# Zero matmuls in the first two passes of a fused attention and MLP kernel, with another order of factors, loads and weight splits

## The chip, the cores and the metric

The kernel runs on one core of a Trainium2 chip. The metric is the device time of one execution in microseconds (us), the median of several runs; lower is better. Besides the runs there is one profiled execution, of which the rows are read.

## What is computed

Attention with a compressive memory over 4 batches, 8 heads, 576 positions and head size 64, then two MLPs of 512 to 2048 to 512 over the 2304 tokens. Cut to what matters:

```python
scores = where(causal, -1e9, q @ k.T / 8)            # per batch and head
local = softmax(scores) @ v                          # sums + 1e-9
q_p = where(q > 0, q, exp(q) - 1) + 1                # phi
mem_out = (q_p @ M_prev) / (q_p @ z_prev + 1e-6)
g = sigmoid(beta)                                    # per head
x = g * mem_out + (1 - g) * local                    # -> [2304, 512]
h = x @ w_in;  x = piecewise(h) @ w_out              # first MLP: 0, (h+1)^2/4, or h
h = x @ w_in2; out = max(0.01 * h, h) @ w_out2       # second MLP
```

## The kernel before

**Passes.** Two heads make a pair; 16 pairs, each in a short and a long part of the queries, make 32 passes (SLOTS). The code runs them as a pipeline of stages n: `stage(n)` gives front = n (scores, row maxima, exponentials, phi, memory product), back = n - 1 (transposes, values, factors sent and spread) and last = n - 2 (x scaled, summed, split). The first eight passes (PLAIN) use plain fp32 products; later ones split each operand into a high and a low fp32r part. So do both MLPs: high by high, low by high and high by low (lines 607 to 609 for the hidden layer, 629 to 631 for the output).

**Opening.** The first six stages (OPENING) have an order of their own on each queue (`opening(n)` on the sync queue SP, ScalarE, VectorE and GpSimd). From stage 6 on every stage has eight slots k, and the products of the first MLP are put between the slots of the attention on TensorE; unit U is two hidden tiles of 128 over a chunk of 256 tokens. The first products (`hidden`, line 583) stand in slots 6 and 7 of stage 5 on TensorE, the first outputs (`output`, line 612) in slot 4 of stage 6. In the first two stages (passes 0 and 1) TensorE has scores, memory product, transposes and values alone, with waits between.

**Factors.** The norms of the memory product lie along columns; two small DMAs (`cut_norms`, lines 341 and 342) bring them to rows of `rn`, beside the sums of the exponentials. `factors` on VectorE (lines 938, 940, 942) adds a tiny number, inverts and multiplies with the gates; it signals `rn_gated`. TensorE turns the sums (line 563), ScalarE copies them out (line 696), SP sends norms and sums to DRAM (lines 349, 355), and `spread_factors` (line 365) reads them back, spread over the partitions. Then `scale_memory` and `finish` (lines 1141 to 1149 on GpSimd, 1017 to 1023 on VectorE in stage 5) make x, and `split_slot` splits it (line 820 high on ScalarE, line 1052 low on VectorE).

**Loads.** In the opening SP loads the raw rows (q, k, memory) of pass n + 2 behind the spread of stage n, then the values of pass n + 1. Weights of the first MLP come in units of two hidden tiles: `load_first(u)` (w_in) and `load_second(u)` (w_out), 512 KB each, are issued from ScalarE's queue for u = 0, 1, 2, the rest from SP. `load_second(1)` is issued at the end of ScalarE's stage 3.

**Weight splits.** The high part is copied on ScalarE (lines 799, 804 for two tiles at once, 809 and 812 for one), the low part of w_in on GpSimd (lines 1192, 1197), that of w_out on VectorE (lines 1042, 1047). The dictionary `WEIGHTS_AT` says behind which slot (n, k) weight tile 4 to 15 is split, for all three engines alike: before at (6, 3), (6, 5), (6, 7), (7, 1), (7, 3), (7, 5), (7, 7), (8, 1), (8, 3), (8, 5), (8, 7), (9, 1).

**Other names used.** Line 480 is the scores, 905 the row maxima, 662 the exponentials with their sums, 951, 713 and 956 the three steps of phi, 516 the memory product, 678 its copy out, 531 the transposes of the weights of attention, 683 and 911 their copies for the first and the second head, 544 the values. An engine works its queue strictly in order, and waits are written by hand on counters.

Of the kernel before, what the change touches and what calls it, by code (L numbers as in the profile page):

```python
# [10 lines left out]
P = 128  # L11
# [87 lines left out]
G0 = 50  # L99
# [6 lines left out]
OTHER_BANKS = 6  # L106


WEIGHTS_AT = {((G0 + 1 + 2 * i) // 8, (G0 + 1 + 2 * i) % 8): 4 + i for i in range(12)}

LOAD_WEIGHTS_AT = {(6, 1): 3, (6, 5): 4, (7, 1): 5, (7, 5): 6, (8, 1): 7}

# [38 lines left out]
def build(nc, short, long, vv, beta, wa1, wb1, wa2, wb2, out):  # L151
# [5 lines left out]
    with ExitStack() as ctx:  # L157
# [156 lines left out]
        def _(sp):  # L314
# [21 lines left out]
            def cut_norms(n):  # L336

                w = QL[part(n)] // D
                sp.wait_ge(mem_out, n + 1)
                after(sp, rn_sum, n)  # L340
                sp.dma_start(rn[0:D, 6:6 + w], mem_place(n)[D:D + 1, 0, 0:w * D].rearrange("o (p i) -> o p i", p=D)).then_inc(n_cut, 16)
                sp.dma_start(rn[0:D, 11:11 + w], mem_place(n)[0:1, 1, 0:w * D].rearrange("o (p i) -> o p i", p=D)).then_inc(n_cut, 16)
# [56 lines left out]
            def opening(n):  # L399
                front, back, last = stage(n)  # L400
                if back is not None:
                    send_sums(back)
                cut_norms(front)
                if back is not None:
                    spread_factors(back)
                load_qkm(front + 2)
                load_v(front + 1)
                if last is not None:
                    store_tail(last)
                send_norms(front)  # L410
# [60 lines left out]
        def _(pe):  # L471
# [76 lines left out]
            def values(b):  # L548
                pe.wait_ge(v_lo, split_before(b + 1))
                for h in range(2):  # L550
# [6 lines left out]
                                             start=(j == 0 and pt is PTh), stop=(j == len(blocks) - 1 and pt is PTl))  # L557
                    last.then_inc(pv_done, 1)

            def turn_sums(b):  # L560

                pe.wait_ge(rn_gated, b + 1)
                pe.transpose(At[0:6, 0, 512 - P:512], rnr[:, 0:6], ident[:, :]).then_inc(rt_done, 1)

            def slot(n, k):
                front, back, _ = stage(n)
                if k == 0 and front is not None:
                    scores(front)
                if k == 2:
                    if front is not None:  # L570
                        after(pe, pt_lo, weights_before(front - 1))
                        if front >= OTHER_BANKS:
                            pe.wait_ge(max_done, tiles_before(front) + NT[part(front)])
                    if back is not None:
                        turn_sums(back)
                    if front is not None:
                        memory(front)
                if k in (3, 4) and back is not None:
                    transposes(back, k - 3, n)
                if k == 5 and back is not None:  # L580
                    plain_values(back) if back < PLAIN else values(back)
# [30 lines left out]
            def output(U, a):  # L612
# [25 lines left out]
                if a == 1:  # L638
                    last.then_inc(y_done, 1)

            pe.wait_ge(consts_ready, 2)
            for g in range(G_END):
                slot(g // 8, g % 8)
# [11 lines left out]
        def _(sc):  # L655
# [101 lines left out]
            def opening(n):  # L757
                front, back, last = stage(n)
                if n == 1:
                    split_first(0)  # L760
                    split_second(0)
                if n == 0:
                    exps(front, 0)
                memory_out(front)
                if back is not None:
                    sums_out(back)
                    plain_weights(back)
                if n > 0:
                    exps(front, 0)
                if n == OPENING - 1:  # L770
                    split_first(1)
                    split_slot(last)
                    load_first(2)
                    load_second(2)
                if n > 0:
                    phi_exponent(front + 1)
                exps(front, 1)
                if n == 0:
                    phi_exponent(front + 1)
                if last is not None and n < OPENING - 1:  # L780
                    split_slot(last)
                if n == 2:
                    load_first(1)
                if n == 3:
                    load_second(1)
                if n == OPENING - 1:
                    split_second(1)

# [110 lines left out]
        def _(ve):  # L899
# [86 lines left out]
            def opening(n):  # L986
                front, back, last = stage(n)
                row_max(front, 0)
                row_max(front, 1)
                if n == 0:  # L990
                    lay_gates()
                if n == 1:
                    split_second(0)
                if n == OPENING - 1:
                    finish(last)
                if back is not None:
                    plain_weights(back)
                if n == OPENING - 1:
                    split_slot(last)
                least_q(front + 1)  # L1000
                phi_sum(front + 1)
                if back is not None:
                    plain_sum(back)
                factors(front)
                if last is not None and n < OPENING - 1:
                    split_slot(last)
                if n == OPENING - 1:
                    split_second(1)
# [110 lines left out]
        def _(gp):  # L1119
# [31 lines left out]
            def slot(n, k):  # L1151
                front, back, last = stage(n)
                coming = n + 1 if n + 1 < SLOTS else None
                if k == 0 and last is not None:
                    if n == OPENING:
                        gp.wait_ge(wa_lo, 4)
                        scale_memory(last)
                    finish(last)
                if k == 0 and back is not None and back >= PLAIN:
                    v_low(back)  # L1160
                split_next = coming is not None and coming >= PLAIN
                if k == 4 and split_next:
                    k_low(coming)
                if k == 6 and split_next:
                    f_low(coming)
                if k == 7 and back is not None:
                    if split_next:
                        gp.wait_ge(f_lo, split_before(coming + 1))
                    else:
                        gp.wait_ge(g_lo, (8 * n + 6 - G0) // 4 + 1)  # L1170
                    scale_memory(back)

            def opening(n):
                front, back, last = stage(n)
                if n == 1:
                    split_first(0)
                if last is not None and n < OPENING - 1:
                    if last == 0:
                        gp.wait_ge(wa_lo, 2)
                    else:  # L1180
                        gp.wait_ge(x_done, last)
                    scale_memory(last)
                    finish(last)
                if n == OPENING - 1:

                    gp.wait_ge(x_lo, last + 1)
                    split_first(1)
# [75 lines left out]
```

## Time and profile before

| | us |
|---|---|
| median of 3 runs | 1042.03 (1041.58 to 1043.38) |
| profiled execution | 1044.11 |
| its span, first to last instruction | 1042.3 |
| TensorE busy in the span | 1019.0 (98%) |
| VectorE, ScalarE, GpSimd busy | 424.9, 531.2, 426.6 |
| mean granted TensorE clock | 0.995 |

The page gives the busy time of each engine, the waits, and the timeline of instructions. Matmuls overlap, so that a busy TensorE isn't always at its peak. PE is TensorE, DVE VectorE, ACT ScalarE, POOL GpSimd; SPq and ACTq are the queues that issue DMAs. L942 is line 942 of the kernel.

### The profile page before, as it was taken

The numbers are of one execution on the slowest core, as the hardware profiler recorded it, in microseconds if no ns is written. First come the engines' busy times: TensorE is split into PE (matmuls) and PEld (weight loads), VectorE is DVE, ScalarE is ACT, GpSimd is POOL, SyncE is SP. The second block draws the span as 40 slices with busy tenths as digits, with TensorE's granted clock in tenths as the row PEclk, the third lists the DMA queues.
The fourth block names the chain that finished last, engine by engine and source line by source line (L and its number), as shares of the span: only waits on it lengthen the run. The fifth ranks groups of instructions, "written<-read, shape, count | busy, mean of one in ns | idle before, by whom it ended". The sixth has DMA issues, their size and how long they took to land.

```text
span 1042.3 us, 18210 instructions
## 1 busy us (share of the span) xinstructions
PE 1019.0 (98%) x7008; PEld 921.3 (88%) x7008; DVE 424.9 (41%) x1082; ACT 531.2 (51%) x1153; POOL 426.6 (41%) x380
## 2 busy tenths in 40 slices
PE   6799999999999999999999999999999999999997
PEld 4589999999999999999999999888888888888896
DVE  6667656655555555555531237211121221211111
ACT  5578777767676766767643457222222222322221
POOL 2367746465546445464432258322222222222221
PEclk9899999999999999999999999999999999999999
DMA  5565222322322322232201056000100100100010
GB/s 137 156 176 178 51 85 63 79 63 69 88 58 61 84 66 69 75 63 64 68 19 42 21 182 220 4 21 1 61 21 1 61 21 1 39 22 0 1 42 20
DMA packets 81638, 66.44 MB, mean 64 GB/s; under 512 B 52816, under 2 KB 71184, under 8 KB 81552
## 3 DMA queue, kind: packets, MB, share of 16 engines
q1 hardware_dynamic: 80688, 62.14, 22.0%
q10 hardware_dynamic: 864, 3.15, 1.0%
q8 instruction: 55, 0.90, 0.4%
q14 instruction: 31, 0.25, 0.1%
HBM read 54.53 MB, written 10.66 MB: 63 GB/s over the span
## 4 chain that ended last, share of the span: by engine, by line
PE 89%; issue 2%; ACT 2%; DMA 2%; DVE 2%; POOL 1%; SPq 0%; POOLq 0%; DVEq 0%; ACTq 0%
PE Hp L607 13%; PE Hp L609 12%; PE Hp L608 12%; PE Yp L629 7%; PE Yp L630 6%; PE Yp L631 6%; PE At L635 6%; PE At L637 6%; PE At L636 6%; PE At L556 5%; PE At L531 4%; PE At L480 4%; PE At L516 2%; ACT prob L662 1%; DMA Rh_raw<-short 1%
## 5 line engine op out<-in xcount | busy, mean ns | idle before, releaser
L1202 POOL TENSOR_TENSOR Gl<-Gl_raw,Gh 128x512 fp32r<-128x512 f32 x144 | 192.3, 1336 | 429.9 <-ACT Gh L850 429.7
L607 PE MATMUL Hp<-Xh,WAh 128*128 128x256 f32 (+1 forms) x704 | 217.7, 309 | 1.1 <-POOL WAl L1197 1.1
L608 PE MATMUL Hp<-Xl,WAh 128*128 128x256 f32 (+1 forms) x704 | 212.6, 302 | 0.0
L609 PE MATMUL Hp<-Xh,WAl 128*128 128x256 f32 (+1 forms) x704 | 212.6, 302 | 0.0
L1068 DVE TENSOR_TENSOR Gl_raw<-Hp,Gl_raw 128x512 f32<-128x512 f32 x72 | 49.8, 691 | 296.9 <-ACT Gl_raw L842 296.9
L629 PE MATMUL Yp<-Gh,WBh 128*128 128x256 f32 x576 | 169.8, 295 | 0.1
L630 PE MATMUL Yp<-Gl,WBh 128*128 128x256 f32 x576 | 162.6, 282 | 0.0
L631 PE MATMUL Yp<-Gh,WBl 128*128 128x256 f32 x576 | 162.5, 282 | 0.0
L842 ACT ACTIVATE Gl_raw<-Hp 128x512 f32<-128x512 f32 x72 | 43.1, 598 | 229.7 <-PE Hp L609 229.7
L607 PEld LDWEIGHTS Hp<-Xh,WAh 128*128 128x128 f32 x704 | 134.1, 190 | 10.4 <-issue 1.9
L850 ACT ACTIVATE Gh<-Gl_raw 128x512 fp32r<-128x512 f32 x144 | 91.0, 632 | 100.1 <-DVE Gl_raw L1068 52.2
L608 PEld LDWEIGHTS Hp<-Xl,WAh 128*128 128x128 f32 x704 | 134.3, 191 | 5.0
L609 PEld LDWEIGHTS Hp<-Xh,WAl 128*128 128x128 f32 x704 | 134.2, 191 | 5.0
L629 PEld LDWEIGHTS Yp<-Gh,WBh 128*128 128x128 f32 x576 | 109.8, 191 | 5.5 <-issue 4.7
L630 PEld LDWEIGHTS Yp<-Gl,WBh 128*128 128x128 f32 x576 | 110.0, 191 | 0.0
L631 PEld LDWEIGHTS Yp<-Gh,WBl 128*128 128x128 f32 x576 | 109.8, 191 | 0.0
L662 ACT ACTIVATE prob<-prob,negmax 128x320 f32<-128x320 f32 (+2 forms) x160 | 87.8, 550 | 28.0 <-DVE negmax L905 28.0
L635 PE MATMUL At<-WBh,Gh 128*128 128x512 f32 x256 | 99.6, 389 | 0.0
L636 PE MATMUL At<-WBl,Gh 128*128 128x512 f32 x256 | 99.6, 389 | 0.0
L637 PE MATMUL At<-WBh,Gl 128*128 128x512 f32 x256 | 99.6, 389 | 0.0
L1070 DVE SCALAR_TENSOR_TENSOR Gl_raw<-Gl_raw,Hp 128x512 f32<-128x512 f32 x72 | 49.4, 686 | 101.7 <-ACT Gl_raw L846 101.7
L844 ACT ACTIVATE Gl_raw<-Hp,half 128x512 f32<-128x512 f32 x72 | 49.2, 683 | 63.2 <-PE Hp L609 63.0
(149 smaller groups left out, 1968.4 us busy)
## 6 DMA issues: line engine op xcount, KB each, us to landing
raw<-long SPq DMA_DIRECT2D x16, 480.0 KB, 4.6
WAl_raw<-w_in SPq DMA_DIRECT2D x13, 512.0 KB, 5.1
WBl_raw<-w_out SPq DMA_DIRECT2D x13, 512.0 KB, 3.7
Vs_raw<-vv SPq DMA_DIRECT2D x16, 320.0 KB, 3.4
yT_scratch<-xraw SPq DMA_DIRECT2D x9, 512.0 KB, 3.9
prob<-yT_scratch SPq DMA_DIRECT2D x9, 512.0 KB, 4.7
raw<-short SPq DMA_DIRECT2D x11, 384.0 KB, 4.3
bc<-rn_scratch SPq DMA_DIRECT2D x32, 128.0 KB, 2.9
```

Source lines behind the costliest of these rows:

```text
L607: pe.matmul(h, WAh[:, f, j, :], xh, start=(j == 0), stop=False)
L608: pe.matmul(h, WAh[:, f, j, :], xl, start=False, stop=False)
L609: last = pe.matmul(h, WAl[:, f, j, :], xh, start=False, stop=(j == DT - 1))
L629: pe.matmul(y, WBh[:, f, w], gh, start=(f == 0 and j % 2 == 0), stop=False, skip_group_check=True)
L630: pe.matmul(y, WBh[:, f, w], gl, start=False, stop=False, skip_group_check=True)
L631: last = pe.matmul(y, WBl[:, f, w], gh, start=False, stop=(f == FT - 1), skip_group_check=True)
L635: pe.matmul(y, gh[:, w], WBh[:, f, :], start=(f == 0), stop=False)
L636: pe.matmul(y, gh[:, w], WBl[:, f, :], start=False, stop=False)
L637: last = pe.matmul(y, gl[:, w], WBh[:, f, :], start=False, stop=(f == FT - 1))
L662: sc.activation(p, p, ACT.Exp, scale=-1.0, bias=negmax[:, h, i:i + 1], accum_out=rn[:, col[h]:col[h] + 1]).then_inc(p_exp, 1)
L850: sc.activation(Gh[:, U % 2, :], act[:, U % 2, :], ACT.Copy).then_inc(g_hi, 1)
L1202: gp.tensor_tensor(Gl[:, U % 2, :], act[:, U % 2, :], Gh[:, U % 2, :].bitcast(F32), ALU.subtract).then_inc(g_lo, 1)
```

## The change

Before its first scores TensorE multiplies zeros (the mask tile, not yet filled, by itself) six times, three times more behind the memory product of pass 0, five times behind the scores of pass 1. On VectorE the factors of stage 0 stand ahead of the sum of phi. GpSimd's first weight split waits for these factors. SP loads the raw rows in stages 0 to 3 ahead of the spread. ScalarE's second w_out load goes from stage 3 to stage 5, where x is split ahead of the second w_in tiles, which are split behind the issues of the loads. Six of the twelve weight splits move by one slot: weight 4 later, weights 6, 8, 10, 12 and 14 earlier, and where one stands in slot 6, GpSimd waits for it ahead of the scaling in slot 7.

```diff
-WEIGHTS_AT = {((G0 + 1 + 2 * i) // 8, (G0 + 1 + 2 * i) % 8): 4 + i for i in range(12)}
+WEIGHTS_AT = {(6, 4): 4, (6, 5): 5, (6, 6): 6, (7, 1): 7, (7, 2): 8, (7, 5): 9, (7, 6): 10, (8, 1): 11, (8, 2): 12, (8, 5): 13, (8, 6): 14, (9, 1): 15}
@@ sync, opening(n)
                 cut_norms(front)
+                if n < OPENING - 2:
+                    load_qkm(front + 2)
                 if back is not None:
                     spread_factors(back)
-                load_qkm(front + 2)
+                if n >= OPENING - 2:
+                    load_qkm(front + 2)
                 load_v(front + 1)
@@ tensor
+            def keep_warm(times):
+
+                for _ in range(times):
+                    pe.matmul(At[:, 3, 0:S - P], mask[:, 0:P], mask[:, 0:S - P], start=True, stop=True)
+
...
                     scores(front)
+                    if front == 1:
+                        keep_warm(5)
...
                         memory(front)
+                    if front == 0:
+                        keep_warm(3)
...
+            pe.wait_ge(consts0, 2)
+            keep_warm(6)
             pe.wait_ge(consts_ready, 2)
@@ scalar, opening(n)
                 if n == OPENING - 1:
-                    split_first(1)
                     split_slot(last)
+                    load_second(1)
                     load_first(2)
                     load_second(2)
+                    split_first(1)
...
-                if n == 3:
-                    load_second(1)
@@ vector, opening(n)
                 least_q(front + 1)
+                if n == 0:
+                    factors(front)
                 phi_sum(front + 1)
                 if back is not None:
                     plain_sum(back)
-                factors(front)
+                if n > 0:
+                    factors(front)
@@ gpsimd, slot(n, 7)
                         gp.wait_ge(g_lo, (8 * n + 6 - G0) // 4 + 1)
+                    if (n, 6) in WEIGHTS_AT:
+                        gp.wait_ge(wa_lo, WEIGHTS_AT[n, 6] + 1)
                     scale_memory(back)
@@ gpsimd, opening(n)
                 if n == 1:
+
+                    gp.wait_ge(rn_gated, 1)
                     split_first(0)
```

## Rows read from the trace of the kernel before

**Rows 1.** Busy time by stretch: from:to, length, engines, clock, DMA share, GB/s.
```profile
0.00:53.60 53.60, 39.40 (x222) 29.74 (x222) 33.16 (x168) 31.24 (x99) 15.23 (x24) 0.94 0.55 152
...
120.00:600.00 480.00, 480.00 (x4103) 461.77 (x4103) 247.20 (x670) 317.05 (x706) 231.98 (x221) 1.00 0.26 63
```

**Rows 2.** Waits of TensorE, whole span: us in total, times, longest.
```profile
PE At L563 <- DVE rnr L942: 7.0, 5, 3.4
...
PE Hp L480 <- DMA Rh_raw<-short: 1.7, 1, 1.7
PE At L544 <- DVE PTh_raw L911: 1.6, 1, 1.6
PE Hp L607 <- POOL WAl L1197: 1.1, 1, 1.1
```

**Rows 3.** Timeline, stages 0 and 1, VectorE and GpSimd: start, duration, what [idle before].
```profile
10.79 0.49 DVE L956 SCALAR_TENSOR_TENSOR phi<-Rh_raw,phi 128x320 f32<-128x320 f32 x1 [1.14 <-ACT phi L713]
...
11.86 2.34 POOL L1192 TENSOR_TENSOR WAl<-WAl_raw,WAh 128x1024 fp32r<-128x1024 f32 x1 [9.12 <-ACT WAh L799]
...
12.18 2.06 DVE L942 TENSOR_TENSOR rnr<-rnr,rn_gate 128x16 f32<-128x16 f32 x1
...
15.87 1.21 DVE L1042 TENSOR_TENSOR WBl<-WBl_raw,WBh 128x1024 fp32r<-128x1024 f32 x1
...
18.64 0.82 DVE L911 COPY PTh_raw<-At 128x640 f32<-128x640 f32 x1 [1.55 <-PE At L531]
...
22.04 0.17 DVE L942 TENSOR_TENSOR rnr<-rnr,rn_gate 128x16 f32<-128x16 f32 x1
```

**Rows 4.** Timeline of TensorE: memory products and values of three stages.
```profile
14.59 1.44 PE L516 MATMUL At<-phi,Rh_raw 64*128 64x320 f32 x4
...
18.43 2.38 PE L544 MATMUL At<-PTh_raw,Vs_raw 128*128 128x320 f32 x12
...
22.56 0.81 PE L516 MATMUL At<-phi,raw 64*128 64x320 f32 x4
...
50.61 3.17 PE L544 MATMUL At<-PTh_raw,Vs_raw 128*128 128x320 f32 x12
```

**Rows 5.** Busy time by stretch, 46 to 52 us; granted clock third from the end.
```profile
46.00:52.00 6.00, 5.67 (x20) 4.21 (x21) 5.01 (x25) 3.27 (x10) 0.00 (x0) 0.50 0.68 170
```

**Rows 6.** Timeline of SP's DMA issues in stage 3, and VectorE in stage 4.
```profile
32.20 0.59 SPq L342 DMA_DIRECT2D rn<-mem  x1
...
34.49 1.26 SPq L365 DMA_DIRECT2D bc<-rn_scratch  x2
35.84 0.54 SPq L329 DMA_DIRECT2D Rh_raw<-short  x1
...
43.33 0.33 DVE L951 TENSOR_SCALAR phi<-Rh_raw 128x320 f32<-128x320 f32 x1 [3.08 <-DMA Rh_raw<-short]
```

**Rows 7.** Timeline of stage 5, several engines.
```profile
49.93 0.49 DVE L1023 TENSOR_TENSOR PTl_raw<-PTl_raw 128x320 f32<-128x320 f32 x1
...
53.59 0.36 PE L607 MATMUL Hp<-Xh,WAh 128*128 128x256 f32 x1
...
54.07 2.11 DVE L956 SCALAR_TENSOR_TENSOR phi<-raw,phi 128x320 f32<-128x320 f32 x1 [0.54 <-ACT phi L713]
...
55.26 1.04 ACT L804 ACTIVATE WBh<-WBl_raw 128x1024 fp32r<-128x1024 f32 x1
```

**Rows 8.** Timeline of stage 6, GpSimd and VectorE.
```profile
58.77 1.83 POOL L1141 TENSOR_TENSOR bc<-mem,bc 64x320 f32<-64x320 f32 x2 [2.94 <-issue]
...
62.44 1.36 POOL L1202 TENSOR_TENSOR Gl<-Gl_raw,Gh 128x512 fp32r<-128x512 f32 x1
...
66.08 1.34 DVE L1047 TENSOR_TENSOR WBl<-WBl_raw,WBh 128x512 fp32r<-128x512 f32 x1 [1.20 <-ACT WBh L812]
...
67.34 0.81 DVE L911 COPY PTh_raw<-At 128x640 f32<-128x640 f32 x1
```

**Rows 9.** Line 794, the three w_out loads issued by ScalarE: landing.
```profile
DMA to landing us min/median/max: 5.1/6.7/7.1
```

## The prediction

> **What bounds the kernel now.** I read the busy time by stretch first, then TensorE's waits, then the timeline of the first 75 us. From 120 to 600 us TensorE is busy all 480 us; in the first 53.6 us it works 39.4 [rows 1]. There six attention stages run with no product of the first MLP beside them; the first such product (line 607) starts at 53.59 [rows 7]. So a microsecond taken out ahead of it comes out of the total, as long as nobody else becomes late. TensorE's waits name the places [rows 2]: 7.0 us in five waits for the gated factors of line 942 (the longest 3.4), 1.7 us for a load of raw rows, and behind the opening 1.6 us for the weights copied at line 911 and 1.1 us for a weight part of GpSimd. The four make 11.4 us: nearly all that this change can reach, apart from the clock.
>
> **Clock.** The four memory matmuls (line 516) take 1.44 us at 14.59 and 0.81 us at 22.56 [rows 4]: 1.2 GHz and 2.4 GHz. From 46 to 52 us the granted clock is 0.50, so 1.2 GHz again [rows 5], after the 1.7 us wait for raw rows [rows 2] and one for factors behind it; the values of line 544 take 3.17 us there, against 2.38 at 18.43 [rows 4].
>
> **Part 1, zeros on TensorE.** Six matmuls of 448 bf16 columns go ahead of the first scores, three behind the first memory product, five behind the second scores. No row shows this shape. From 120 to 600 us 4103 matmuls, of 256 columns for the most part, take 480 us, 0.117 us each [rows 1]; by columns that is 0.20 us for 448, and 0.41 at half the clock. So six take 2.5 us at most, three 1.2, five 2.1. The five stand in the gap of 3.4 us ahead of the first factors, of which part 2 leaves 1.5, so they reach its end at most; the six stand in the wait for the first rows, the three in that for the first row maxima. Cost 0, bound +0.4. What they may buy is 2.4 GHz already in stage 1: 0.6 us on its memory product (1.44 - 0.81) and about as much on the transposes.
>
> **Part 2, the factors of stage 0.** Line 942 takes 2.06 us at 12.18 and 0.17 at 22.04 [rows 3]. It ends with GpSimd's weight split (line 1192, from 11.86 for 2.34 us). The change lets this split wait for the factors, so they end at 12.36 instead of 14.24. They now stand ahead of the sum of phi (line 956, 0.49 us, [rows 3]), which the second memory product needs; that starts at 12.9 instead of 14.59. What is late next is DVE: its row maxima ran from there to 15.87 (1.7 us), now from 12.9 to 14.6; then comes its own split (line 1042, 1.21 us), which I expect held by GpSimd's, now at work from 12.8 to 15.1, so 16.3. Then the copy of line 911 starts, at 16.3 instead of 18.64: **-2.3**. With the clock low TensorE needs from memory to this copy the 4.05 us of before (14.59 to 18.64), thus 16.95: -1.7. Queued behind GpSimd's new wait is only stage 0's scaling, whose factors land only after they have been sent out and back.
>
> **Part 3, raw rows ahead of the spread.** In stage 3 the second cut is issued at 32.20 and takes 0.59 us; the spread (line 365) comes at 34.49, since it waits for both sends, and the raw rows of stage 5 behind it at 35.84 [rows 6]. In the same stage ScalarE issues a weight load of 512 KB. DVE has the rows at 43.33, after 3.08 us idle [rows 6]. Now they go at 32.8, and that weight load is moved to stage 5. Even if they took the same 7.5 us they would land at 40.3, when DVE wants them (43.33 - 3.08 = 40.25). **-3.1**; lower bound of the gain 1.5, should the small sends of this stage be crowded by them. The spread is moved behind 384 KB: on it hangs the scaling, which GpSimd starts as soon as it lands (2.94 us idle ahead of the one at 58.77, [rows 8]), and for that one stage later the split of x. I take 0 and keep +1.0. The stores of tails and the sends behind keep their order. The cuts may land sooner with thinner traffic, 0 to -0.4: **-0.1**.
>
> **Part 4, stage 5.** Without the wait for rows the clock should stay at 2.4 GHz: memory takes 0.6, values 0.8 us less. DVE's finish (line 1023) ends at 50.42 [rows 7]; behind it stand the copy of line 911 (0.82), half the values (1.2) and the first MLP product: 52.4, where it was 53.59. **-1.1**, bounds 0 and -2.0 (the whole of what the low clock costs, with the transposes). ScalarE now splits x ahead of the weights, so that this product isn't kept waiting by it.
>
> **Part 5, the moved load of w_out.** The three loads of this line took 5.1 to 7.1 us to landing [rows 9], each behind or beside another load; this one now heads its queue. From the finish at 50.42 ScalarE came to its split (line 804) at 55.26 [rows 7], 4.8 us later; with 0.5 us less of exponentials in front it will want it after some 4.2. I take 5 us, so that ScalarE waits 0.8 us; unit 0's next step is DVE's, which is the later one there, held by GpSimd's second weight split as at 54.07, and TensorE loses nothing: 0. At 7.1 us ScalarE stands for 2.9 us, with unit 0's activation, the exponentials and the memory copy behind it; TensorE loses 2.6.
>
> **Part 6, order of weight splits.** At 66.08 DVE splits weight 4 for 1.34 us, and the copy of line 911 comes behind it at 67.34 [rows 8]; for it TensorE waits 1.6 us [rows 2]. With the split one slot later the copy comes first: **-1.6**. Weights 4 and 5 are then the latest; some of it comes back there, 0 to +1.0, I take **+0.4**. GpSimd's waits for its own split ahead of the scaling are of 0.1 us and cost TensorE nothing. The 1.1 us for a weight part [rows 2] end a run of GpSimd work that starts with a part of ScalarE; weight 12 now goes ahead of the copies, weight 14 ahead of the scaling, and the sum of the work is the same. Bounds 0 and -1.1, I take **-0.4**.
>
> Sum: -2.3 - 0.1 - 3.1 - 1.1 - 1.6 + 0.4 - 0.4 = -8.2 us. The profiled execution took 1044.11 us (its span 1042.3), so 1035.9. That execution lies 2.08 above the median of the runs, 1042.03; against the median the forecast is **1033.8 us**.
>
> The row of the values at 18.43, 2.38 us, shows the fast pace right behind the transposes of line 531 [rows 4]; if the clock rose for what TensorE did before, transposes were more than half of it. The Trainium skill ("TensorE: Matmul & The Clock Gate", Part 4) says that transposes don't count as busy for the clock; the trace speaks against it here. By that rule the clock could fall back in stage 1 behind the zeros, which is what rival (a) prices.
>
> **Rivals.** (a) The zeros don't bring the clock, or it falls back: no row shows zeros, or bf16, at work. Part 2 gives 1.7 instead of 2.3; if stage 5 drops too, part 4 gives 0.1: 1033.8 + 0.6 + 1.0 = 1035.4. (b) GpSimd's split, let go by the factors, is under way before DVE's sum of phi. DVE was held so at 54.07, for 2.11 us [rows 7]. Then memory starts at 15.2, DVE's maxima and its split end at 18.2, and part 2 gives 0.4: 1035.7. Against it: DVE has the sum next in its queue and waits for nothing more, GpSimd must first see the semaphore. (c) Part 5 at its bound: 1036.4. (d) The weight parts, not TensorE, bound stages 6 to 9: GpSimd was the last once already [rows 2]. Then the 1.6 us come back at weight 5 or at the later one: 1035.4. (e) **Slower than before:** stage 4's spread meets 1.5 MB of weights where it met 1.0. GpSimd's scaling (58.77) and, 5.0 us later, the end of the first low part (line 1202, 62.44 + 1.36) hang on it [rows 8], and for this TensorE waits at its first output. All ahead is 6.6 us earlier, so TensorE waits when the scaling starts after 52.2, and the kernel is slower than before from 60.4, that is if the landing comes 1.6 us later than before although it is issued 6 us sooner: 1043 or more.
>
> **How the numbers follow.** Chances: forecast 50%, (a) 10%, (b) 9%, (c) 13%, (d) 12%, (e) 3%, a mixture that leaves less than a quarter of the gain 3%. The range goes from the good bounds (-2.3, -0.4, -3.1, -2.0, -1.6 and -1.1 with nothing given back, 1031.5) to (c) together with (b) (1038.3). About 0.2%, 2.1 us, is what a measurement of this kernel can tell from no change: faster 0.94, same 0.03, slower 0.03.
>
> **What would show it.** Line 942 of stage 0 at 0.2 us, ending near 12.4; line 516 at 0.8 us near 13; line 1042 held to 16.3; line 942 of stage 1 done at 19.9. No wait of line 480 for raw rows but the first. Clock 1.00 through stage 5, line 607 first at 47.0. No wait of line 544 in stage 6. The forecast is wrong with 1.4 us for line 516 at 13 us (a), a sum of phi of over 2 us (b), ScalarE idle ahead of line 804 (c), new waits of line 607 for line 1197 (d), and one of line 629 for line 1202 (e).

## The result, and the profile after

The changed kernel takes 1041.64 us (median of 20 runs, 1039.72 to 1043.29) against 1042.89 us (median of 20 runs, 1040.79 to 1045.25) of the kernel before beside it: a ratio of 0.9985, 95% interval 0.9978 to 0.9992, so about 1.6 us faster. Forecast were 8.2 us less, 1033.8 us. The profiled execution took 1041.99 us, its span 1040.2 (before 1044.11 and 1042.3).

Busy time by stretch, changed kernel, columns as in [rows 1] (length; then TensorE, its weight loads, VectorE, ScalarE, GpSimd; clock, DMA share, GB/s):

```profile
0.00:53.60 53.60, 43.58 (x259) 31.98 (x259) 35.08 (x170) 33.99 (x106) 17.50 (x24) 0.94 0.57 159
...
120.00:600.00 480.00, 480.00 (x4104) 461.77 (x4103) 246.07 (x668) 314.92 (x702) 231.70 (x221) 1.00 0.26 63
```

Its waits of TensorE, to be laid beside [rows 2]. Line numbers moved: 563, 516, 531, 544, 607, 629 are now 571, 519, 534, 547, 619, 641; on VectorE 942, 956, 911, 917, 1042, 1047 are 955, 969, 924, 930, 1058, 1063; on GpSimd 1192, 1197, 1141, 1202 are 1212, 1217, 1157, 1222.

```profile
PE At L571 <- DVE rnr L955: 5.0, 5, 1.9
PE At L483 <- issue: 2.3, 2, 1.6
PE Hp L619 <- POOL WAl L1217: 1.9, 3, 1.1
...
PE At L547 <- DVE PTh_raw L924: 0.9, 2, 0.7
```

The waits for factors fell by 2.0 us, that for raw rows (1.7) is gone, that for the copied weights fell by 0.7. New are 2.3 us of the scores ("issue": the profile shows no releaser) and 0.8 us more for weight parts. So the pattern that was forecast is there, and 3.1 us of other waits grew behind it. The places where TensorE stood, as start times in both traces (the eighth group is the eighth block of hidden products, line 607/619, in stage 8):

| start of | before | after | difference | forecast |
|---|---|---|---|---|
| turned sums of pass 1 (line 563/571) | 22.36 | 20.40 | -2.0 | -2.3 |
| turned sums of pass 3 | 36.54 | 35.87 | -0.7 | -2.4 |
| turned sums of pass 4 | 46.33 | 43.50 | -2.8 | -5.5 |
| first MLP product | 53.59 | 49.27 | -4.3 | -6.6 |
| scores of pass 6 | 56.68 | 54.00 | -2.7 | -6.6 |
| first MLP output | 63.85 | 61.18 | -2.7 | -6.6 |
| second output | 69.31 | 64.81 | -4.5 | -8.2 |
| scores of pass 7 | 73.79 | 70.05 | -3.7 | -7.8 |
| hidden products at the eighth group | 98.50 | 96.36 | -2.1 | -7.8 |

Behind 100 us the difference stays at 2.1 us to the end. The wait of 1.1 us for a weight part, which part 6 meant to shorten, stands at 117.39 before and is as long in TensorE's timeline of the changed kernel:

```profile
115.27 0.39 PE L619 MATMUL Hp<-Xh,WAh 128*128 128x256 f32 x1 [1.10 <-POOL WAl L1217]
```

**Stage 1.** Timeline of the changed kernel; [rows 3] and [rows 4] have the same steps of before:

```profile
12.15 0.17 DVE L955 TENSOR_TENSOR rnr<-rnr,rn_gate 128x16 f32<-128x16 f32 x1
12.24 0.48 DVE L969 SCALAR_TENSOR_TENSOR phi<-Rh_raw,phi 128x320 f32<-128x320 f32 x1
...
12.38 0.27 PE L571 MATMUL At<-ident,rnr 128*6 128x128 f32 x1 [1.70 <-DVE rnr L955]
12.46 2.47 POOL L1212 TENSOR_TENSOR WAl<-WAl_raw,WAh 128x1024 fp32r<-128x1024 f32 x1 [9.72 <-DVE rnr L955]
...
12.78 1.44 PE L519 MATMUL At<-phi,Rh_raw 64*128 64x320 f32 x4
...
14.36 1.65 DVE L1058 TENSOR_TENSOR WBl<-WBl_raw,WBh 128x1024 fp32r<-128x1024 f32 x1
...
16.68 0.82 DVE L924 COPY PTh_raw<-At 128x640 f32<-128x640 f32 x1 [0.67 <-PE At L534]
```

The factors take 0.17 us and end at 12.3, the sum of phi follows at once, and GpSimd's split is held back for the factors. VectorE's own split is held to 16.0. But the memory product takes 1.44 us, the slow pace, and the copy waits for TensorE's transposes, not for VectorE. The clock, by stretch:

```profile
13.00:16.00 3.00, 3.00 (x13) 2.14 (x14) 3.00 (x18) 1.12 (x3) 1.93 (x1) 0.50 0.31 71
37.00:40.00 3.00, 3.00 (x13) 2.87 (x14) 2.37 (x20) 2.38 (x8) 2.12 (x3) 0.50 0.31 61
```

TensorE's timeline of the changed kernel ahead of it, the first zeros and pass 0's memory product:

```profile
1.51 2.42 PE L566 MATMUL At<-mask 128*128 128x448 bf16 x6 [1.51 <-POOL mask L1225]
...
5.99 0.76 PE L519 MATMUL At<-phi,raw 64*128 64x320 f32 x4
```

The zeros did bring the clock up, since this product took 0.76 us, the fast pace (1.42 us in the kernel before), but it was lost again by 13 us, after a wait of 1.7 us for the factors, and once more at 37 us, after one of 1.9 us.

**Stages 2 to 4.** Timeline of SP, VectorE and TensorE, changed kernel:

```profile
27.34 0.54 SPq L373 DMA_DIRECT2D left_scratch<-xt  x1
...
31.23 0.93 SPq L329 DMA_DIRECT2D Rh_raw<-short  x1
...
33.71 0.49 DVE L930 COPY xt<-At 128x320 f32<-128x320 f32 x1 [1.04 <-DMA left_scratch<-xt]
...
35.11 0.61 DVE L955 TENSOR_TENSOR rnr<-rnr,rn_gate 128x16 f32<-128x16 f32 x1
...
35.87 0.27 PE L571 MATMUL At<-ident,rnr 128*6 128x128 f32 x1 [1.88 <-DVE rnr L955]
...
40.52 0.32 DVE L964 TENSOR_SCALAR phi<-Rh_raw 128x320 f32<-128x320 f32 x1
```

The raw rows of pass 5 go out 4.6 us earlier than in [rows 6], and VectorE finds them there. But in stage 3 its copy of the values (line 930) now waits 1.04 us for the store of pass 0's tail, 32 KB, issued at 27.34 and landed only 6.3 us later, behind raw rows, spread and values and beside a 512 KB weight load. The factors of pass 3 stand behind this copy, and their three steps then take 1.5 us (34.26 to 35.72) beside work of GpSimd, where they took 0.9 us before.

**Stages 5 and 6.** Timeline of the changed kernel, several engines:

```profile
50.77 2.38 POOL L1212 TENSOR_TENSOR WAl<-WAl_raw,WAh 128x1024 fp32r<-128x1024 f32 x1 [9.21 <-DMA bc<-rn_scratch]
...
50.99 2.50 DVE L969 SCALAR_TENSOR_TENSOR phi<-raw,phi 128x320 f32<-128x320 f32 x1 [2.31 <-ACT phi L727]
...
52.73 1.06 ACT L817 ACTIVATE WBh<-WBl_raw 128x1024 fp32r<-128x1024 f32 x1 [0.46 <-DMA WBl_raw<-w_out]
53.42 0.48 DVE L930 COPY xt<-At 128x320 f32<-128x320 f32 x1
...
54.00 1.30 PE L483 MATMUL At<-raw 64*128 64x320 f32 x12 [1.61 <-issue]
...
56.10 1.84 POOL L1157 TENSOR_TENSOR bc<-mem,bc 64x320 f32<-64x320 f32 x2 [2.95 <-issue]
...
59.77 1.35 POOL L1222 TENSOR_TENSOR Gl<-Gl_raw,Gh 128x512 fp32r<-128x512 f32 x1
```

The scores of pass 6 wait in code for the values' copy of pass 4 (`x_sum`, line 495 before, 498 here). It stands behind the sum of phi, which GpSimd's split holds for 2.5 us. Before, both ended together (the copy at 56.6, the scores at 56.68), so no wait showed there. Thus 1.6 us of the 4.3 won in the opening go at once. The factors of pass 4, on which the scaling of line 1157 hangs, were sent for at 47.13 and let it start only at 56.10.

### The profile page after: what moved, and what is told of

Same layout as the page of the kernel before. It is cut to its first block, busy times and chain, and to the rows that moved or that the text cites. A ratio compares the mean times of both kernels' runs of the same rounds, so it can differ in the third digit from the quotient of the medians.

```text
span 1040.2 us, 18241 instructions
## 1 busy us (share of the span) xinstructions
PE 1020.5 (98%) x7022; PEld 920.9 (89%) x7022; DVE 426.4 (41%) x1082; ACT 531.2 (51%) x1153; POOL 424.8 (41%) x380
## 4 chain that ended last, share of the span: by engine, by line
PE 88%; POOL 1%; issue 0%; DVE 0%; POOLq 0%; ACT 0%
PE Hp L619 13%; PE Hp L620 12%; PE Hp L621 12%; PE Yp L641 7%; PE Yp L642 6%; PE Yp L643 6%; PE At L649 6%; PE At L648 6%; PE At L647 6%; PE At L559 5%; PE At L534 4%; PE At L483 4%; PE At L519 1%; PE Yp L647 1%; PE Yp L648 1%; PE Yp L649 1%
## 5 line engine op out<-in xcount | busy, mean ns | idle before, releaser
L863 ACT ACTIVATE Gh<-Gl_raw 128x512 fp32r<-128x512 f32 x144 | 91.0, 632 | 99.0 <-DVE Gl_raw L1084 52.2
L1138 POOL TENSOR_TENSOR Rl<-raw,Rh 128x704 fp32r<-128x704 f32 (+1 forms) x24 | 36.5, 1523 | 109.7 <-ACT Rh L722 109.7
```

Source lines behind the costliest of these rows:

```text
L863: sc.activation(Gh[:, U % 2, :], act[:, U % 2, :], ACT.Copy).then_inc(g_hi, 1)
```

## The experiments

All were timed in 5 rounds beside the kernel before. They ran on more than one chip, so the ratios compare them. "First product" and "first output" are lines 607/619 and 629/641 of each trace; "group 8" is the row of the eighth group above. Each trace is one execution, and not always a typical one: that of e10 took 3.4 us more than the median of its kernel, those of e1 and e9 1.7 and 1.4 us less, those of e3, e4 and e12 1.1 to 1.3 us more, and that of the kernel before 1.2 us more. The interval of a ratio reaches 0.7 to 1.4 us to either side, so kernels whose intervals overlap aren't told apart by their times.

| kernel | median, us | before beside it | ratio (95%) | first product | first output | group 8 |
|---|---|---|---|---|---|---|
| changed | 1041.64 | 1042.89 | 0.9985 (0.9978 to 0.9992) | 49.27 | 61.18 | 96.36 |
| e1 | 1040.93 | 1043.61 | 0.9981 (0.9968 to 0.9994) | 48.08 | 59.72 | 93.55 |
| e5 | 1039.98 | 1043.61 | 0.9968 (0.9956 to 0.9980) | 48.58 | 58.83 | 93.99 |
| e3 | 1042.14 | 1043.61 | 0.9987 (0.9978 to 0.9996) | 49.66 | 62.97 | 97.56 |
| e4 | 1040.98 | 1043.61 | 0.9978 (0.9970 to 0.9987) | 49.31 | 61.67 | 96.36 |
| e2 | 1039.84 | 1043.42 | 0.9972 (0.9962 to 0.9983) | 47.84 | 59.80 | 93.95 |
| e6 | 1038.37 | 1043.42 | 0.9960 (0.9946 to 0.9973) | 48.70 | 58.76 | 92.89 |
| e7 | 1040.80 | 1043.42 | 0.9981 (0.9971 to 0.9992) | 49.67 | 61.00 | 94.87 |
| e8 | 1042.63 | 1043.42 | 0.9992 (0.9984 to 1.0001) | 51.74 | 62.29 | 96.61 |
| e9 | 1038.02 | 1043.28 | 0.9951 (0.9938 to 0.9964) | 47.38 | 57.57 | 91.55 |
| e10 | 1043.56 | 1043.28 | 1.0004 (0.9994 to 1.0015) | 51.24 | 65.28 | 100.92 |
| e11 | 1039.22 | 1043.28 | 0.9962 (0.9950 to 0.9975) | 48.71 | 58.96 | 92.89 |
| e12 | 1042.71 | 1043.28 | 0.9997 (0.9988 to 1.0006) | 54.28 | 64.62 | 98.50 |

**e1: the copy ahead of the held sum of phi.**

```diff
+                if n == OPENING - 1:
+                    plain_sum(back)
                 phi_sum(front + 1)
-                if back is not None:
+                if back is not None and n < OPENING - 1:
                     plain_sum(back)
```

> The changed kernel with one edit: in stage 5 VectorE copies the values of pass 4 (line 930) ahead of the sum of phi that GpSimd's split holds for 2.5 us. Theory A (the held sum is what the scores of pass 6 wait for, and the 1.6 us wait is lost time): those scores start at about 52.3 instead of 54.0, and all behind them 1.6 us earlier; 1.6 us less than the changed kernel. Theory B (the factors of pass 4, landing at 56.0 behind 1.5 MB of weights, are as late: GpSimd's scaling at 56.1 and the first low part at 59.8 to 61.1 for the first output at 61.2): the scores move, but the first output waits for the low part at 61.1; 0 to 0.3 us less than the changed kernel.

The scores follow the first products without a wait now, 3.0 us behind their start instead of 4.7. The start of the first output comes 11.6 us behind the first product, in the changed kernel 11.9: of the 1.6 us only 0.3 is kept there. TensorE's timeline of e1 shows the new wait:

```profile
59.72 0.39 PE L641 MATMUL Yp<-Gh,WBh 128*128 128x256 f32 x1 [1.54 <-POOL Gl L1224]
```

GpSimd's timeline of e1 shows what it hangs on:

```profile
54.74 1.81 POOL L1159 TENSOR_TENSOR bc<-mem,bc 64x320 f32<-64x320 f32 x2 [3.43 <-issue]
56.63 0.87 POOL L1165 TENSOR_TENSOR xt<-xt,bc 128x320 f32<-128x320 f32 x1
57.58 0.86 POOL L1167 TENSOR_TENSOR xt<-xt,bc 128x320 f32<-128x320 f32 x1
58.40 1.27 POOL L1224 TENSOR_TENSOR Gl<-Gl_raw,Gh 128x512 fp32r<-128x512 f32 x1
```

Theory B holds in the trace as far as the first output: the scaling starts when the factors of pass 4 have landed, and the first low part (line 1224) stands behind it on GpSimd. Further on it doesn't: group 8 starts 45.5 us behind the first product, in the changed kernel 47.1, since the changed kernel's waits of 0.69 us for the scores of pass 7 and 0.31 us for a weight part at 77.84 are absent in e1. What is lost at the first output is so in part won back at the weights. Whether the total gains 1.6 us or 0.3, the ratio can't tell: its interval covers that of the changed kernel.

**e5: two loads behind w_out's split as well.**

```diff
                     split_slot(last)
                     load_second(1)
-                    load_first(2)
-                    load_second(2)
                     split_first(1)
...
                 if n == OPENING - 1:
                     split_second(1)
+                    load_first(2)
+                    load_second(2)
```

> As e1, and the loads of the weights of unit 2 (1 MB) are issued behind the split of w_out's unit 1 at the end of ScalarE's stage 5, not ahead of it. Theory A: same as e1. Theory B: the spread of pass 4 meets 0.5 MB instead of 1.5 MB and lands by 52 us instead of 56.0, so that the first output starts at about 59.6 instead of 61.2: 1.6 us less than the changed kernel, and 1.3 to 1.6 less than e1, unless the loads of unit 2 now come too late for weight 4 (then a new wait of line 619 for line 1217 at 62 us).

The first output comes 10.3 us behind the first product, 1.6 less than in the changed kernel, and waits 0.2 us for the low part. The factors of pass 4 let GpSimd start its scaling 6.4 us after their spread was issued (47.34), in e1 9.0 us after it (45.70):

```profile
53.75 1.83 POOL L1159 TENSOR_TENSOR bc<-mem,bc 64x320 f32<-64x320 f32 x2 [2.95 <-issue]
```

So theory B holds for the first output. Ratio 0.9968: 1.8 us less than the changed kernel by the ratios (0.9985 - 0.9968 = 0.0017 of 1043), and their intervals overlap only slightly; 1.4 less than e1, whose interval overlaps. At group 8, 45.4 us behind the first product, the trace is no better than that of e1: the weight waits stand in the way, as e6 shows below.

**e3: no zeros.** The three calls of `keep_warm` and the wait ahead of them are left out; the result is the same, since the zeros feed nothing.

```diff
                     scores(front)
-                    if front == 1:
-                        keep_warm(5)
...
                         memory(front)
-                    if front == 0:
-                        keep_warm(3)
...
-            pe.wait_ge(consts0, 2)
-            keep_warm(6)
             pe.wait_ge(consts_ready, 2)
```

> The changed kernel without its 14 zero matmuls, everything else kept. Forecast of the document: the clock stays at 1.2 GHz through stages 0 and 1, and 0.6 us are lost there, so 0.6 more than the changed kernel. Rival (the zeros bring 2.4 GHz at 5.9 us but lose it at 12.75, ahead of the memory product and the transposes that could use it): the memory product of pass 1 takes 1.44 us in both, and the time differs by no more than 0.3 us.

The ratio is that of the changed kernel, 0.9987 against 0.9985, and the first product starts 0.4 us later. The memory product of pass 1 takes 1.44 us in both. The rival holds: 14 zero matmuls bought nothing that can be measured.

**e4: more zeros.**

```diff
                     if front == 1:
-                        keep_warm(5)
+                        keep_warm(13)
+                    if front == 3:
+                        keep_warm(3)
+                    if front == 4:
+                        keep_warm(8)
```

> The changed kernel with 13 zero matmuls behind the scores of pass 1 instead of 5, and 3 and 8 more behind the scores of passes 3 and 4, where TensorE waits 1.0 to 1.9 us. If the lost clock (1.2 GHz from 12.75 to 16.16 and from 36.64 to 40.05) is what kept stage 1 at -1.9 and took 0.96 us in stage 4, it is 2.4 GHz through 5 to 1036 us now and the first MLP product starts at about 47.7 instead of 49.3; the total is up to 1.5 us less. Rival: the waits for landings (a tail's store at 33.6, the factors of pass 4 at 56.0) set the pace, and the total moves by less than 0.4 us although the clock is held.

The same two stretches in e4's trace, at full clock:

```profile
13.00:16.00 3.00, 2.81 (x18) 2.02 (x19) 3.00 (x18) 2.17 (x6) 2.14 (x1) 1.00 0.42 106
37.00:40.00 3.00, 1.83 (x13) 1.63 (x12) 2.59 (x20) 3.00 (x10) 1.89 (x3) 1.00 0.30 62
```

The first product starts at 49.31, the changed kernel's at 49.27. Values of stage 1 start 1.1 us earlier, the scores of pass 5 0.4, and by the factors of pass 4 it is all gone, waited off for landings. The rival holds for the path. The ratio, 0.9978, is lower, but its interval overlaps those of the changed kernel and of e3, so that a gain of up to about 1 us from a clock held throughout is neither shown nor excluded.

**e2: the weight splits at their slots of before**, the rest as changed.

```diff
-WEIGHTS_AT = {(6, 4): 4, (6, 5): 5, (6, 6): 6, (7, 1): 7, (7, 2): 8, (7, 5): 9, (7, 6): 10, (8, 1): 11, (8, 2): 12, (8, 5): 13, (8, 6): 14, (9, 1): 15}
+WEIGHTS_AT = {((G0 + 1 + 2 * i) // 8, (G0 + 1 + 2 * i) % 8): 4 + i for i in range(12)}
...
-                    if (n, 6) in WEIGHTS_AT:
-                        gp.wait_ge(wa_lo, WEIGHTS_AT[n, 6] + 1)
                     scale_memory(back)
```

> The changed kernel with the weight splits back at their slots of before. Theory of the document's part 6: the wait of 1.6 us for the copy of line 911 (924 here) in stage 6 is back and 1.2 to 1.6 us are lost against the changed kernel. Rival (weights are the bound of stages 6 to 8, and what the other order wins in stage 6 it gives back at 70, 78, 83 and 96 us): the wait is back at about 63 us, the later waits are gone, and the total is within 0.4 us of the changed kernel.

Against both: by the ratios it is faster than the changed kernel and not slower, 0.9972 against 0.9985, some 1.3 us, though the intervals overlap a little. That it is 1.2 us slower, as the theory had it, is excluded. From first output to group 8 it takes 34.15 us, the changed kernel 35.18. It had the copy's wait of 1.2 us in stage 6, and none of those at 78 and 96 us.

**e6: only weight 4 moved.** e5, with the slots of e2 for all weights but the fourth:

```diff
+WEIGHTS_AT = {**{((G0 + 1 + 2 * i) // 8, (G0 + 1 + 2 * i) % 8): 4 + i for i in range(1, 12)}, (6, 4): 4}
...
-                    if (n, 6) in WEIGHTS_AT:
-                        gp.wait_ge(wa_lo, WEIGHTS_AT[n, 6] + 1)
```

> e5 with only weight 4 moved (slot 4 instead of 3 of stage 6), the other eleven at their slots of before. If the five weights moved ahead are what delays TensorE at 78 and 96 us (0.3 and 0.5 us for line 1217) and at 70 us (0.7), these waits go and the 1.6 us of stage 6 are kept: 1 to 1.5 us less than e5. If the waits come from TensorE being earlier than the weights can be, whatever their order, they move to weight 5 or 6 (64 to 70 us) and the total stays within 0.4 us of e5.

0.8 us less than e5 by the ratios, whose intervals overlap, and 34.13 us from first output to group 8 against 35.16 (from first product 44.2 against 45.4). Waits of TensorE behind 60 us in e5:

```profile
PE Hp L619 <- POOL WAl L1219: 1.8, 3, 1.1
PE At L483 <- issue: 0.7, 1, 0.7
```

And the same in e6:

```profile
PE Hp L619 <- POOL WAl L1217: 1.0, 1, 1.0
PE At L483 <- issue: 0.8, 1, 0.8
```

The two waits for weights (at 75.5 and 94.0 in e5, at 78 and 96 in the changed kernel) are gone, that of the scores at 68 stays: so the five weights moved ahead, with GpSimd's waits for them, caused the former, and the latter comes with weight 4 (e12 has it too, e2 doesn't).

**e7: the order of the factors alone** (part 2, on the kernel before).

```diff
                 least_q(front + 1)
+                if n == 0:
+                    factors(front)
                 phi_sum(front + 1)
...
-                factors(front)
+                if n > 0:
+                    factors(front)
...
                 if n == 1:
+                    gp.wait_ge(rn_gated, 1)
                     split_first(0)
```

> The kernel before with part 2 alone: factors of stage 0 ahead of the sum of phi, GpSimd's first split behind them. The first factors are gated at 12.4 instead of 14.2 and stage 2 starts 1.9 us earlier. Theory A (a microsecond taken out of the opening comes out of the total): 1.5 to 2 us less than before. Theory B (from stage 3 on the opening goes by what lands on the DMA queues, which starts no earlier for stage 3's weight load and rows): the gain is down to 0.5 or less where the first MLP product starts, and the total is within 0.5 us of before.

Theory A: 2.0 us less than before (0.9981), at least as much as the whole change. Its first product starts at 49.67, only 0.4 later than with all the other edits of the opening (less than executions of one opening differ by, below), and its first output even earlier, 61.00. Of the 3.9 us at the first product 1.8 are the factors' own; most of the rest is the raw rows of stage 3, which landed at 40.1 and not at 43.3, so that TensorE waited 0.25 us for them where it had waited 1.7. Yet rows and w_out load stood in their old order.

**e8: raw rows ahead of the spread alone** (part 3's order, on the kernel before).

```diff
+                if n < OPENING - 2:
+                    load_qkm(front + 2)
                 if back is not None:
                     spread_factors(back)
-                load_qkm(front + 2)
+                if n >= OPENING - 2:
+                    load_qkm(front + 2)
```

> The kernel before with part 3 alone: raw rows ahead of the spread in stages 0 to 3; the w_out load stays in stage 3. Forecast of the document's part 3: the raw rows of pass 5 land by 40.3 instead of 43.3 and 1.5 to 3.1 us come out. Rival: the 1.2 MB that the queues carry from 26 to 44 us are the same, so the small sends and cuts of stages 3 and 4 and the tail's store land later instead (copy of the values at line 917 waiting for it), and the first MLP product starts within 1 us of 53.6; total within 0.5 us of before.

The first product starts 1.9 us earlier, outside the rival's bound, yet the turned sums of passes 1 to 3 came 1.0 to 1.3 us later in this execution and the time is 0.9992 (0.9984 to 1.0001): not told from no change. Most of that lateness is the clock: the values of stage 1 took 2.38 us before, from 18.43 on, and 3.25 us here, from 18.91 on, where the granted clock is 0.50 up to 20.5 us.

**e10: the w_out load in stage 5 alone** (parts 4 and 5, on the kernel before).

```diff
                 if n == OPENING - 1:
-                    split_first(1)
                     split_slot(last)
+                    load_second(1)
                     load_first(2)
                     load_second(2)
+                    split_first(1)
...
-                if n == 3:
-                    load_second(1)
```

> The kernel before with parts 4 and 5 alone: the w_out load of unit 1 in stage 5 and x split ahead of the weights. Forecast by the document: the raw rows of pass 5 land with no load beside them, so the 1.7 us wait goes or shrinks; 1 to 2 us less than before. Rival by what e1 and e5 showed: the factors of pass 4 land later behind 1.5 MB, the first low part follows them and the first output waits for it: what the opening wins is lost by 61 us, total within 0.8 us of before.

The opening wins 2.4 us, and by the first output it is 1.4 us behind. This trace is of the slowest of the kernel's runs. TensorE's timeline of e10:

```profile
65.28 0.58 PE L629 MATMUL Yp<-Gh,WBh 128*128 128x256 f32 x1 [2.48 <-POOL Gl L1201]
```

GpSimd's scaling in e10:

```profile
60.29 1.83 POOL L1140 TENSOR_TENSOR bc<-mem,bc 64x320 f32<-64x320 f32 x2 [5.41 <-issue]
```

The stretch behind it in e10, columns as in [rows 1]:

```profile
65.00:71.00 6.00, 5.72 (x20) 5.13 (x21) 4.06 (x6) 4.82 (x11) 2.45 (x3) 0.50 0.30 70
```

The factors of pass 4 reach GpSimd at 60.3, in the kernel before at 58.8 [rows 8], although sent earlier. The wait of 2.5 us is followed by six at 1.2 GHz, which took another 1.2 us (from 1.4 to 2.6 behind at the values of stage 6). The time, 1.0004, says the same without the trace: the rival.

**e12: weight 4 alone** (on the kernel before).

```diff
-WEIGHTS_AT = {((G0 + 1 + 2 * i) // 8, (G0 + 1 + 2 * i) % 8): 4 + i for i in range(12)}
+WEIGHTS_AT = {**{((G0 + 1 + 2 * i) // 8, (G0 + 1 + 2 * i) % 8): 4 + i for i in range(1, 12)}, (6, 4): 4}
```

> The kernel before with weight 4 in slot 4 instead of 3 of stage 6 and nothing else. Part 6's sum: the wait of 1.6 us at 66.6 is gone, weight 5 gives 0 to 1.0 back: 0.6 to 1.6 us less than before. Rival (the weights bound these stages however the slots are): new waits for line 1197 or the scores at 70 to 80 us, total within 0.4 us of before.

The wait for the copy falls to 0.3 us, and from first product to second output the kernel is 1.75 us shorter, as part 6 has it. Scores of pass 7 then wait 0.6 us and the rest goes in stages 7 and 8: at group 8 the gain is 0.7 us (its opening was 0.7 late). Time 0.9997 (0.9988 to 1.0006), not told from no change.

**e9 and e11: which edits are worth their place.** e9 is e6 with one line changed in ScalarE's code:

```diff
-                if n == 2:
+                if n == 3:
                     load_first(1)
```

e11 is e6 without zeros (the lines of e3) and with the raw rows behind the spread, as before (the lines of e8 turned round).

> e6 with the 512 KB load of w_in's unit 1 issued at the end of ScalarE's stage 3 instead of stage 2, so that it doesn't meet the raw rows, values and the tail's store of stage 2. If DMA traffic of stages 2 and 3 sets the factors there (a tail's store landing at 33.6 in the changed kernel, with VectorE waiting 1.0 us for it), the first MLP product starts 0.5 to 1.5 us earlier than in e6, and so does the end. Rival: the load now crowds stage 4's sends as the w_out load did in the kernel before, and the start of the first product stays within 0.5 us or is later.

> e6 without the zeros and with the raw rows behind the spread as in the kernel before: what is left is the order of the factors, the values' copy ahead of the sum of phi, the loads moved in stage 5, and weight 4. If zeros and rows ahead are worth nothing together, it takes the same as e6 within 0.5 us (1038.4 on its chip, ratio 0.996); if the rows ahead do pay once the w_out load is gone, 0.8 to 1.5 us more.

e9 starts its first product 1.3 us earlier than e6 and takes 0.9951 of before (0.9938 to 0.9964), the lowest ratio of all: 5.1 us less. Against e6 (0.9960) that is 0.9 us by the ratios, whose intervals overlap. In its timeline the copy of stage 3 waits for no store, and the factors of pass 3 are turned at 34.19 instead of 35.89 in e6:

```profile
32.55 0.48 DVE L930 COPY xt<-At 128x320 f32<-128x320 f32 x1
...
34.19 0.27 PE L571 MATMUL At<-ident,rnr 128*6 128x128 f32 x1 [0.46 <-DVE rnr L955]
```

With the load in stage 2 the copy waited for the store wherever VectorE came to it before 33.2 us: 1.0 us in the changed kernel and e5, 0.5 in e1 and e2, 0.4 in e6, 1.4 in e4; in e3 and e11 VectorE itself came later (34.36, 33.98) and found it there. (e8 and e10, 2 us later in this stage, waited 0.2 and 0.4 us for it.) That speaks for the load as what held stage 3. The size is less sure: e2, with the load in stage 2, turns these factors at 34.58. e11 has e6's times in the trace to 0.2 us from the first product on and a ratio of 0.9962 against 0.9960: zeros and rows ahead together are worth nothing there that can be measured.

## Why the prediction was wrong

The time forecast, 1033.8 with a range from 1031.5 to 1038.3, was too low by 7.8 us; 0.9 of it is that the kernel before measured 1042.89 beside the change and not 1042.03. The sign was right. Of the 8.2 us forecast, 2.1 came in the traces. Of the 6.1 missing, 2.3 were missing at the first MLP product, 1.6 at the scores of pass 6, about 2.0 in stages 7 and 8 and 0.4 at 115 us; part 6 gave 0.2 more than forecast in stage 6.

**The premise**, that a microsecond out of the opening comes out of the total as long as nobody else becomes late, held for 2.7 of 4.3 us at the first output. It failed where TensorE had not waited before because its supplier was exactly as late: at the scores of pass 6, which need a copy that stands behind the sum of phi held by GpSimd (1.6 us; e1), and right behind it at the first output, which needs the factors of pass 4 (1.5 us in e1; e5 took it away by sending the loads later). How much of this reaches the end isn't settled, since behind it the weights bound TensorE in turn (e1 and e5 at group 8). I had priced the hold of line 956 at 54.07 [rows 7] as a cause of VectorE's lateness, and had not followed who waits for what stands behind it.

**Part 1** (no term of its own in the sum, but 0.6 of part 2's 2.3 us hang on it): zeros in bf16 do raise the clock, but it was gone when stage 1 needed it. That is rival (a) in its second form (it falls back), with stage 5 left at full clock (1.00 from 46 to 52 us). What the clock is worth was over-rated too: in the trace with the clock held throughout (e4) the first product starts no sooner.

**Part 2** (-2.3) was right in mechanism and nearly in size: -2.0, limited by transposes at 1.2 GHz and not by VectorE. Alone it is worth 2.0 us in the total (e7). Rival (b) did not happen: the sum of phi ran first.

**Part 3** (-3.1): the 1.7 us wait for rows went, but the step "I take 0" for what is moved behind or beside these rows failed. The factors of pass 3 came at -0.7 instead of -2.4, since a tail's store landed at 33.6 (1.0 us) and GpSimd's work then slowed them (0.5 us); with the 512 KB load out of stage 2 (e9) there is no such wait. From the turned sums of pass 3 to those of pass 4 the change won 2.2 us, less than the 3.1, of which the dip of the clock took a part. And in e7, with rows and load in their old order, VectorE's wait for the rows fell from 3.1 to 1.6 us and TensorE's from 1.7 to 0.25: much of the term was there to win without this part. In e8, with this part alone, the total can't be told from no change.

**Part 4** (-1.1) came as -1.5: from the sums of pass 4 to the first product.

**Part 5** (0): the load landed 5.2 us after its issue, ScalarE waited 0.46 us ahead of line 817; the term itself is right. The harm is elsewhere, in the spread that meets 1.5 MB: rival (e), told with its mechanism: the scaling starts at 56.1, behind the 52.2 from which it costs and ahead of the 60.4 from which it would have turned the sign. Alone the move costs all that it wins (e10). In the changed kernel TensorE didn't wait at its first output only because it came there later than forecast.

**Part 6** (-1.6 + 0.4 - 0.4): the 1.6 us at the copy came (-2.7 to -4.5), but 2.4 were given back by 96 us; rival (d). I let the five weights that were moved ahead cost nothing, since the sum of the work is the same. e2 and e6 show new waits for them, 1.0 us in the traces between first output and group 8, and some 0.8 to 1.3 us by the ratios, where the intervals overlap. Weight 4 alone keeps 0.7 of its 1.6 us in the trace (e12). The -0.4 for the weight part at 117 us didn't come: that wait was 1.06 us and is 1.10.

By ratios the parts alone make -2.0 (e7), -0.8 (e8), +0.4 (e10) and, for the weights, about +1.3 (changed against e2): -1.1 together, against -1.6 measured for the whole. Of these only the first is clear of no change by itself.

The Trainium skill ("TensorE: Matmul & The Clock Gate", Part 4) says that a transpose in TensorE's transpose mode doesn't count as busy for the clock the same way. The profile shows the transposes of this kernel as matmuls with an identity. In the changed kernel the granted clock is 0.50 from 13 to 16 us. In this stretch the memory product ran to 14.2 and then 1.9 us of transposes, and the values from 16.57 on ran at the fast pace (2.36 us). The clock so rose with transposes running, which were more than half of what TensorE did in the stretch. That speaks against the rule here, as the row in the prediction did; a run without the transposes, which would settle it, wasn't made.

What stays open: how much of the waits at the first output reaches the total, whether the w_in load in stage 3 (e9) gains beyond e6, and how the cost of the weights splits over the five moves. Executions of one and the same opening differ, too: the first product starts at 47.84 in e2 and at 49.27 in the changed kernel, with no edit between them that acts so early. A difference of less than 1.4 us between single traces at that place so tells nothing, and the verdicts on the total rest on the ratios.

## What to carry to other kernels

A wait that shows 0 isn't slack: before crediting the microseconds of an opening to the total, list for every later wait what its supplier waits for, and how late that one is now. DMA that is moved out of one crowded stage lands in another; the small transfers that carry factors should be looked at first there, since with a 1 MB load issued 3 us later they were in use 6.4 us after their issue and not 9.0. And splits of weights moved ahead of copies that TensorE needs can cost it, even with the same sum of work. Last, the simplest edit, another order of the factors alone (e7), gained 2.0 us, as much as all six parts together: time the parts one by one before they are put in one change.

## What was not expected of the hardware

Six bf16 matmuls of zeros, 2.42 us at 1.51, had the memory product of pass 0 run at the fast pace at 5.99 (0.76 us), where it took 1.30 to 1.42 us in all seven traces without zeros: zeros count as work for the clock. But zeros aren't the only way to an early rise: without them the scores at 8.5 us ran fast in e8 and e11, and in the kernel before, e3, e7, e10 and e12 nothing ran fast before 16 us. The clock fell again in stage 1 in the changed kernel, e1, e6 and e9, behind waits of 1.7 to 2.1 us, and did not in e2 and e5, which waited 2.5 and 2.4 us there with the same opening. So such waits may or may not cost it. And a 32 KB store took 6.3 us to land on a queue with 384 KB of raw rows ahead of it and 512 KB beside it.
